# Products of a split activation: high half first, low half last, with one wait for each half

### Which function is being tuned?

```python
# N = 12480 tokens, C = 128, m = 32 inducing rows, d_ff = 2048, all float32
def mab(q, kv):
    s = (q @ kv.T) / sqrt(C)
    a = exp(s - s.max(-1)); a /= a.sum(-1) + 1e-9
    return a @ kv
h = mab(inducing, x)                    # first attention
x = mab(x, h)                           # second attention
t = x @ w_in;  x = (maximum(t, 0) + alpha * minimum(t, 0)) @ w_out      # first network
u = x @ w_in2; out = (u * cos(u)) @ w_out2                              # second network
```

### Which lines change?

The helper `halves`, which issued the three matmuls of one block one after the other, becomes two: `with_hi` issues the two matmuls that read the high half (weight hi, weight lo), `with_lo` the one that reads the low half. For the products into y1 and y2, TensorE waits for the high half of the pair, issues `with_hi` for both blocks (four matmuls), waits for the low half, and issues `with_lo` for both blocks (two matmuls). For the u product only the first block of a tile's first pair has the two waits; the others only change the order of their three matmuls. The matmuls, their operands and the other engines' programs are the same.

```diff
--- before.py
+++ after.py
@@ -355,11 +355,14 @@
 
         @block.tensor
         def _(pe):
-            def halves(out_ap, w_hi, w_lo, v_hi, v_lo, start, stop):
+            def with_hi(out_ap, w_hi, w_lo, v_hi, start):
 
                 pe.matmul(out_ap, w_hi, v_hi, start=start, stop=False, skip_group_check=True)
-                pe.matmul(out_ap, w_hi, v_lo, start=False, stop=False, skip_group_check=True)
-                return pe.matmul(out_ap, w_lo, v_hi, start=False, stop=stop, skip_group_check=True)
+                pe.matmul(out_ap, w_lo, v_hi, start=False, stop=False, skip_group_check=True)
+
+            def with_lo(out_ap, w_hi, v_lo, stop):
+
+                return pe.matmul(out_ap, w_hi, v_lo, start=False, stop=stop, skip_group_check=True)
 
 
             pe.wait_ge(const_set, 3)
@@ -498,7 +501,7 @@
                 s = first_steps(I, q, p)
                 if c.exists():
                     if c.pair == 0:
-                        pe.wait_ge(y1_lo_set, c.tile(1))
+                        pe.wait_ge(y1_hi_set, c.tile(1))
                         if c.static and 2 * c.I + c.q == 0:
                             pe.wait_ge(wi2_hi_set, 4)
                             pe.wait_ge(wi2_lo_set, 1)
@@ -513,8 +516,10 @@
 
                 def first_product(k):
                     b = 2 * c.pair + k
-                    return halves(u_banks(c)[:, k, :], wi2_hi[:, b], wi2_lo[:, b],
-                                  y1_hi[:, c.slot, 0:c.width()], y1_lo[:, c.slot, 0:c.width()], True, True)
+                    with_hi(u_banks(c)[:, k, :], wi2_hi[:, b], wi2_lo[:, b], y1_hi[:, c.slot, 0:c.width()], True)
+                    if c.pair == 0 and k == 0:
+                        pe.wait_ge(y1_lo_set, c.tile(1))
+                    return with_lo(u_banks(c)[:, k, :], wi2_hi[:, b], y1_lo[:, c.slot, 0:c.width()], True)
 
 
                 if c.exists():
@@ -573,12 +578,15 @@
                             pe.wait_ge(lin_lo_set, 1)
                         pe.matmul(y1_ps[:, 0:b_.width()], lin[:], a_t[:, b_.slot, 0:b_.width()], start=not opening, stop=False,
                                   skip_group_check=True)
+                    pe.wait_ge(relu_hi_set, b_.pairs(1))
+                    for k in range(2):
+                        b = 2 * b_.pair + k
+                        with_hi(y1_ps[:, 0:b_.width()], wo1_hi[:, b], wo1_lo[:, b],
+                                relu_hi[:, b_.ring, k, 0:b_.width()], opening and b == 0)
                     pe.wait_ge(relu_lo_set, b_.pairs(1))
                     for k in range(2):
                         b = 2 * b_.pair + k
-                        mm = halves(y1_ps[:, 0:b_.width()], wo1_hi[:, b], wo1_lo[:, b],
-                                    relu_hi[:, b_.ring, k, 0:b_.width()], relu_lo[:, b_.ring, k, 0:b_.width()],
-                                    opening and b == 0, b == FB - 1)
+                        mm = with_lo(y1_ps[:, 0:b_.width()], wo1_hi[:, b], relu_lo[:, b_.ring, k, 0:b_.width()], b == FB - 1)
                     mm.then_inc(y1_mm, 1)
                 if s is not None and s != 0:
                     fill_up(s)
@@ -589,13 +597,17 @@
                         wait(pe, stage_set, d.tile())
                         if d.static and 2 * d.I + d.q == 0:
                             pe.wait_ge(wo2_lo_set, 1)
+                    pe.wait_ge(gate_hi_set, d.pairs(1))
+                    hi, lo = halves_of(d)
+                    for k in range(2):
+                        b = 2 * d.pair + k
+                        with_hi(y2_ps[:, 0:d.width()], wo2_hi[:, b], wo2_lo[:, b], hi[:, k], b == 0)
                     pe.wait_ge(gate_lo_set, d.pairs(1))
                     if closing(d):
                         pe.wait_ge(gate_lo_half, 1 if 2 * d.I + d.q == NT - 2 else d.pair - NP + 4)
-                    hi, lo = halves_of(d)
                     for k in range(2):
                         b = 2 * d.pair + k
-                        mm = halves(y2_ps[:, 0:d.width()], wo2_hi[:, b], wo2_lo[:, b], hi[:, k], lo[:, k], b == 0, b == FB - 1)
+                        mm = with_lo(y2_ps[:, 0:d.width()], wo2_hi[:, b], lo[:, k], b == FB - 1)
                     mm.then_inc(y2_mm, 1)
             tiles(pe, lambda I, q: [step(I, q, p) for p in range(NP)])
 
```

### What does the profiler show before the change?

One profiled execution on the slowest core, in us unless ns is written; L12 is line 12 of the kernel. 1 busy time (PEld: TensorE's weight loads), 2 busy tenths in 40 slices (PEclk: granted clock), 3 DMA queues, 4 the chain that ended last, 5 costly groups with the idle time before them and its releaser, 6 DMA issues.

```text
span 1021.5 us, 14334 instructions
## 1 busy us (share of the span) xinstructions
PE 994.2 (97%) x4809; PEld 799.4 (78%) x4809; DVE 796.8 (78%) x798; ACT 827.3 (81%) x974; POOL 519.5 (51%) x264
## 2 busy tenths in 40 slices
PE   6889999999999999999999999999999999999996
PEld 4447778888888888888888888888888888888875
DVE  6666988788778778778877878878878877877765
ACT  3556888888888888888888888888888888888885
POOL 4202545555555555555555555555554555555554
PEclk9889999999999999999999999999999999999999
DMA  9100000000000000000000000000000000000000
GB/s 342 59 18 1 1 11 1 11 12 1 12 10 0 10 10 0 10 10 0 10 10 0 10 10 0 10 10 6 5 10 10 0 10 10 0 11 11 1 11 15
DMA packets 7661, 17.38 MB, mean 17 GB/s; under 512 B 848, under 2 KB 880, under 8 KB 7120
## 3 DMA queue, kind: packets, MB, share of 16 engines
q1 hardware_dynamic: 7440, 16.98, 4.5%
q10 hardware_dynamic: 192, 0.02, 0.0%
HBM read 10.61 MB, written 6.39 MB: 17 GB/s over the span
## 4 chain that ended last, share of the span: by engine, by line
PE 91%; DVE 3%; issue 2%; ACT 2%; POOL 1%; DMA 0%; SPq 0%; ACTq 0%; DVEq 0%; POOLq 0%
PE y_ps L360 17%; PE y_ps L361 17%; PE y_ps L362 17%; PE u_ps L360 8%; PE u_ps L361 8%; PE u_ps L362 8%; PE t_ps L549 8%; POOL gate_lo L1023 1%; PE t_ps L377 1%; PE y_ps L461 1%; PE y_ps L537 1%; PE y_ps L407 1%; ACT gate_hi L721 1%; PE u_ps L388 1%; PE y_ps L574 1%
## 5 line engine op out<-in xcount | busy, mean ns | idle before, releaser
L1023 POOL TENSOR_TENSOR gate_lo<-gate,gate_hi 128x1024 fp32r<-128x1024 f32 (+1 forms) x199 | 470.1, 2362 | 424.5 <-ACT gate_hi L721 424.5
L950 DVE TENSOR_TENSOR gate<-u_ps,angle 128x1024 f32<-128x1024 f32 (+1 forms) x197 | 237.7, 1206 | 102.6 <-ACT angle L690 102.4
L696 ACT ACTIVATE turns<-u_ps 128x1024 int32<-128x1024 f32 (+1 forms) x198 | 199.9, 1010 | 128.0 <-PE u_ps L362 127.8
L897 DVE SCALAR_TENSOR_TENSOR angle<-turns,u_ps 128x1024 f32<-128x1024 int32 (+1 forms) x198 | 237.5, 1199 | 77.3 <-ACT turns L696 74.5
L917 DVE SCALAR_TENSOR_TENSOR relu_lo<-t_ps,relu_hi 128x1024 fp32r<-128x1024 f32 (+1 forms) x196 | 233.4, 1191 | 4.4 <-ACT relu_hi L707 4.3
L721 ACT ACTIVATE gate_hi<-gate 128x1024 fp32r<-128x1024 f32 (+1 forms) x199 | 207.3, 1042 | 1.5 <-DVE gate L950 1.2
L690 ACT ACTIVATE angle<-angle 128x1024 f32<-128x1024 f32 (+1 forms) x200 | 207.7, 1038 | 1.1 <-DVE angle L897 0.7
L707 ACT ACTIVATE relu_hi<-t_ps 128x1024 fp32r<-128x1024 f32 (+1 forms) x196 | 196.3, 1002 | 5.7 <-PE t_ps L549 5.7
L360 PE MATMUL y_ps<-gate_hi,wo_hi 128*128 128x512 f32 (+1 forms) x398 | 155.5, 391 | 5.8 <-POOL gate_lo L1023 5.4
L360 PE MATMUL u_ps<-y_hi,wi_hi 128*128 128x512 f32 (+1 forms) x396 | 155.7, 393 | 1.1 <-DVE gate L950 1.1
L360 PE MATMUL y_ps<-relu_hi,wo_hi 128*128 128x512 f32 (+1 forms) x402 | 155.5, 387 | 0.1
(11 more groups left out here) (133 smaller groups left out, 887.2 us busy)
## 6 DMA issues: line engine op xcount, KB each, us to landing
out<-out_stage SPq DMA_DIRECT2D x24, 256.0 KB, 2.0
x_nat<-in_x SPq DMA_DIRECT2D x11, 512.0 KB, 10.8
wo<-in_moe_w_out SPq DMA_DIRECT2D x1, 1024.0 KB, 9.8
w_raw<-in_moe_w_in SPq DMA_DIRECT2D x1, 1024.0 KB, 14.1
wi<-in_moe_w_in SPq DMA_DIRECT2D x1, 1024.0 KB, 13.5
w_raw<-in_moe_w_out SPq DMA_DIRECT2D x1, 1024.0 KB, 4.9
x_nat<-in_x SPq DMA_DIRECT2D x2, 256.0 KB, 2.9
x_nat<-in_x SPq DMA_DIRECT2D x1, 96.0 KB, 14.2
```

The lines of the kernel that those rows point to most:

```text
L696: act.activation(turns[:, c.ring, :, 0:c.width()], u_banks(c), ACT.Identity, bias=0.25).then_inc(turns_set, 1)
L897: dve.scalar_tensor_tensor(out=angle[:, c.ring, :, 0:wide], in0=turns[:, c.ring, :, 0:wide], scalar=0.25, in1=u_banks(c), op0=ALU.subtract ...
L950: dve.tensor_tensor(gate_of(e), u_banks(e), angle[:, e.ring, :, 0:e.width()], ALU.mult).then_inc(gate_set, 1)
L1023: pool.tensor_tensor(lo[:, 0:n], gate_of(g)[:, 0:n], hi[:, 0:n], ALU.subtract).then_inc(gate_lo_set, 1)
```

### How long did it take before?

| | us |
|---|---|
| time, median of 3 runs (lowest to highest) | 1025.11 (1025.01 to 1025.31) |
| time of the profiled execution | 1023.25 |
| its span in the profile | 1021.5 |
| TensorE (PE) busy | 994.2 (97%) |
| ScalarE (ACT) busy | 827.3 (81%) |
| VectorE (DVE) busy | 796.8 (78%) |
| GpSimd (POOL) busy | 519.5 (51%) |
| mean granted TensorE clock, of full speed | 0.991 |

### What did the forecast say?

TensorE was taken to bound the kernel almost everywhere. Gains of 2.5 us (loop), up to 0.9 (chain behind GpSimd) and 0.4 (last pair) summed to 3.8 us, taken as 3.1: 1022.0 us, range 1020.6 to 1025.0 us.

### Faster or slower?

New time over old: 0.9949, so faster.

The changed kernel took 1018.57 us (median of 6 runs, 1018.24 to 1021.12), against 1024.63 us before (6 runs, 1023.38 to 1025.31): ratio 0.9949, 95% interval 0.9936 to 0.9962, that is 3.9 to 6.6 us less. It is faster by 0.5%, more than the forecast of 1022.0 us and outside its range. The profiled executions differ by 5.0 us (spans 1021.5 and 1016.5 us), and that difference can be followed through the traces.

What follows compares the result with a forecast made beforehand.

Steps and rivals of the forecast that it cites:

- a discount of 0.7 us for a serial chain: Behind 995 us: the serial chain, with ScalarE working in order, may absorb part, so 3.8 us was taken as 3.1 us.
- the last pair: At the kernel's end: the last pair's narrow products, 0.11 us each, give 0.4 us.
- the loop: Narrow tile after 957 us: two steps fall from 7.96 to about 7.05 us, TensorE's work then binds; 2.5 us over some eight steps.
- The steady stretch: Between 100 and 500 us: TensorE is busy 398.63 of 400 us and no matmul or weight load goes, so unchanged.
- strongest counter-argument: Two more satisfied waits in about 195 steps, 0.02 us each, add 8 us, giving about 1030 us; slower: chance 0.09.
- Nothing changes ahead of the end: Ahead of 957 us: no gain was counted; what changes lies at the end, in the last, narrow tile.
- The chain behind the GpSimd operation at 1000.74 us: Behind GpSimd's operation at 1000.74 us, near the end: up to 0.9 us more gained.

### Why the gain was forecast in the right place and too small

The main cause of the measured gain is that four of the six matmuls of a y2 product run while GpSimd makes the low half of the gate, in the last 60 us of the kernel. With this one product split and nothing else, the kernel took 1020.36 us, by the ratio 4.5 us less than before; its trace has 4.44 us of that behind the last copy into a_t, and that of the changed kernel 4.42. The relu product's split adds 0.62 us near the start, and 4.42 + 0.62 = 5.04 us is the difference of the two traces. The prediction said 3.1 us, 1022.0 us with a range from 1020.6 us; the kernel took 1018.57 us. The place and the mechanism of the main gain were right. What failed are terms of the sum: a discount of 0.7 us for a serial chain that absorbs nothing, nothing for the first tile (0.62 us), 0.4 us for the last pair instead of 0.78, and 2.5 us for the loop instead of 2.76.

- **The steady stretch stays as it is, and waits that are already satisfied cost nothing: right.** From the third copy into a_t to the last, the kernel took 828.23 us before and 828.22 us after, with two more waits in each of its steps. The prediction's strongest counter-argument, that each satisfied wait costs 0.02 us, would have shown as some 7 us here. On this the Trainium skill (TensorE: Matmul & The Clock Gate, "Step-by-step: what each phase is for") says that TensorE pulls weight loads ahead of matmuls in flight while the matmuls keep program order. The trace agrees as far as no wait is open: the load for the gate product starts at 505.65 us with the matmul ahead of it. Behind an open wait the load stood too: 0.36 us at 90.41 us.

- **Nothing changes ahead of the end: wrong, 0.62 us.** The prediction looked at the steady stretch and took it for all that comes before 957 us. In the first tile relu_lo is late, and TensorE waited for it twice, 0.36 and 0.55 us at its weight loads (PEld). VectorE isn't late by work of its own: it stood idle for ScalarE's relu_hi ahead of both, 1.82 and 0.58 us, so relu_lo is the end of a serial chain, t product, relu_hi, relu_lo.

```profile
89.14 1.22 DVE L917 SCALAR_TENSOR_TENSOR relu_lo<-t_ps,relu_hi 128x1024 fp32r<-128x1024 f32 x1 [1.82 <-ACT relu_hi L707]
...
91.59 1.22 DVE L917 SCALAR_TENSOR_TENSOR relu_lo<-u_ps,relu_hi 128x1024 fp32r<-128x1024 f32 x1 [0.58 <-ACT relu_hi L707]
```

The page of the profile put only 0.1 us of idle time at the relu product, because the modelled end of each matmul (0.39 us at a distance of 0.23) covers short gaps; the wait stood in the rows of the weight loads:

```profile
L360 PE MATMUL y_ps<-relu_hi,wo_hi 128*128 128x512 f32 (+1 forms) x402 | 155.5, 387 | 0.1
...
L360 PEld LDWEIGHTS y_ps<-relu_hi,wo_hi 128*128 128x128 f32 x402 | 75.5, 188 | 17.6 <-DVE relu_lo L917 0.9
```

With the relu product's split alone the stretch from the second to the third copy into a_t fell from 29.25 to 28.63 us and no other did. The idle time of the loads overstates the price: from the product with a_t ahead of the first wait to the transposes behind the second, TensorE needed 4.61 us before (89.76 to 94.37) and 4.01 us after (89.79 to 93.80).

- **The loop through GpSimd shortens to TensorE's own 3.6 to 3.65 us a step: right in mechanism, a little short in size.** Two steps fell from 7.96 to 7.30 us. With only two matmuls moved ahead of the wait they took 7.51 us; 7.96 less two matmuls is 7.50. The forecast was 2.5 us over eight steps (0.3 x 8 is 2.4; 3.98 less 3.65, times eight, 2.6). The narrow tile's steps gave 1.92 us, less than that. Of the seven distances between its t products from 957.47 to 986.80 us, three stayed as they were (4.35, 3.67 and 4.32 us before, 4.34, 3.65 and 4.33 after), and the other four gave 0.62, 0.63, 0.18 and 0.48 us. But the loop goes on for two more steps, from the last narrow t product to the last wide u matmul: 7.72 us before (986.80 to 994.52), 6.88 after (984.29 to 991.17). Together 2.76 us.

- **The chain behind the GpSimd operation at 1000.74 us gives up to 0.9 us: right.** From that operation to the transposes it was 4.19 us (1000.74 to 1004.93) before and 3.27 us after (997.43 to 1000.70), 0.92 us less, four matmuls of 0.23 us. The serial work of ScalarE, VectorE and GpSimd ahead of it kept its length: 6.22 us before (994.52 to 1000.74), 6.26 after (991.17 to 997.43). The terms are complete: 2.76 + 0.92 + 0.78 us, less these 0.04, are the 4.42 us behind the last copy into a_t.

- **The last pair gives 0.4 us: half of what it is.** The prediction counted the last y2 product only, whose four matmuls ahead of the wait are 0.44 us. Before, TensorE waited for the low half at two earlier narrow pairs of the end too (0.40 us at 1013.39 and 0.50 at 1014.81 us). These low halves come no earlier in the changed kernel, but the product at 1013.39 us is over sooner, and ScalarE's last gate_hi waited for it (0.31 us): it started 9.47 us behind the transposes of tile 23 (1014.40 less 1004.93) and starts 9.13 us behind them now (1009.83 less 1000.70). From the transposes of tile 23 to the last ones the time fell by 0.78 us, from 12.90 to 12.12; with two matmuls moved instead of four it fell by 0.44. How the 0.78 us divide between the two is read from the traces and not tested.

```profile
1013.39 0.36 PE L360 MATMUL y_ps<-gate_hi,wo_hi 128*128 128x192 f32 x1 [0.40 <-POOL gate_lo L1023]
...
1014.40 0.52 ACT L721 ACTIVATE gate_hi<-gate 128x384 fp32r<-128x384 f32 x1 [0.31 <-PE y_ps L362]
...
1014.81 0.35 PE L360 MATMUL y_ps<-gate_hi,wo_hi 128*128 128x192 f32 x1 [0.50 <-POOL gate_lo L1023]
```

- **The discount from 3.8 to 3.1 us for a serial chain that would absorb part: wrong.** With the split in the narrow tile's eight steps only, the gain there was 1.92 us, and all that follows took 31.01 us against 31.03 before: here the serial chain starts earlier and ends earlier by as much. With the split behind those steps only, its trace is 2.30 us shorter there; the two parts make 4.22 of 4.44 us.

- **The rest of the miss is the reference.** The forecast subtracted from 1025.11 us, while later runs of the same kernel gave 1023.38 to 1025.31 us and the two traces differ by 5.0 us, not by 6.1. The interval of the ratio, 3.9 to 6.6 us, holds both. Had the terms been sized rightly, 1025.11 - 5.0 = 1020.1 us would still have been above what was measured. Where the surplus lies isn't shown, as only one run of each kernel has a trace here; the start is the likely place, since in eight traces of the kernels the same work up to the second copy into a_t took 66.56 to 69.92 us, and what follows repeats far more closely.

- The new order by itself has no part in it: with the waits left ahead of the products the kernel took 1025.01 us, ratio 1.0004 (0.9993 to 1.0014). Nor, as far as the traces tell, has the split of the u product, which was not run alone: the relu split alone and the gate split alone gave 0.62 + 4.44 = 5.06 us, and the two traces differ by 5.04.

TensorE's busy share shows none of this: 97% before and after, with the same 4809 matmuls, busy 994.2 us and then 990.4 us. The Trainium skill (Perfetto Trace Analysis, "Identifying the Most-Contended Engine") warns that the matmul busy share isn't a good measure of how near TensorE is to its limit; here the trace agrees, since 5.0 us went and the share stood still. In the first 64 us alone, ahead of any effect of the change, the busy time differed by 1.8 us (49.57 and 47.74 us, at a mean granted clock of 0.87 and 0.92).

### What carries over to other kernels?

When an engine waits for the later of two inputs ahead of a whole group of products, put the products that need only the early input first and the wait behind them; in these runs a wait that is already satisfied cost nothing in 828 us of back-to-back matmuls. The gain is in the stretches where the producer is late, in this kernel the first and the last tile: count every such wait there, and each product moved counts once in the loop it leaves, down to the floor of the engine's own work. Look for short waits at the weight loads too, and do not discount a gain for a serial chain behind it that keeps its length.

### What did the runs show of the hardware that was not expected?

The start of the program varies more than the effect of some of these edits. The stretch to the second copy into a_t took 66.56 to 69.92 us in eight traces, and the granted clock in the first 64 us was 0.84 to 0.92 of 2.4 GHz (a mean of its two levels). The slowest start (69.92 us) had 0.84, but 66.56 us had 0.87 and 67.82 us had 0.92, so the clock alone doesn't order them; what else does is open. From there on, the same work repeats to 0.02 us in stretches of 30 us, and to 0.35 us in 828 us, which is why the stretches and not the whole times carry the verdicts above.
